# A convolution and two-layer MLP kernel: later weight loads, identity products at the start, and another order of VectorE and ScalarE work in the half-width steps

**Trace summary.** One profiled execution on the slowest core, in us unless ns is written; L12 is line 12 of the kernel. 1 busy time (PEld: TensorE's weight loads), 2 busy tenths in 40 slices (PEclk: granted clock), 3 DMA queues, 4 the chain that ended last, 5 costly groups with the idle time before them and its releaser, 6 DMA issues.

```text
span 1215.5 us, 25787 instructions
## 1 busy us (share of the span) xinstructions
PE 1185.0 (97%) x10556; PEld 1064.2 (88%) x10556; DVE 899.3 (74%) x987; ACT 679.8 (56%) x780; POOL 3.7 (0%) x11
## 2 busy tenths in 40 slices
PE   4989999999999999999999999999999999999998
PEld 4889789898898989889898898989889898898997
DVE  6769778786777868778786777868778786876564
ACT  5766454655555564554655555564555655555553
POOL 1000000000000000000000000000000000000000
PEclk9989999999999999999999999999999999999999
DMA  8311001000000100000000000100000000000000
GB/s 193 88 34 45 33 14 37 1 18 31 17 32 0 49 0 17 32 15 34 0 20 29 17 32 0 49 0 17 32 17 32 0 21 28 13 0 2 14 1 26
DMA packets 12958, 31.63 MB, mean 26 GB/s; under 512 B 1156, under 2 KB 7938, under 8 KB 12928
## 3 DMA queue, kind: packets, MB, share of 16 engines
q1 hardware_dynamic: 12928, 31.19, 8.3%
HBM read 24.89 MB, written 6.29 MB: 26 GB/s over the span
## 4 chain that ended last, share of the span: by engine, by line
PE 93%; DVE 3%; ACT 1%; DMA 1%; issue 1%; SPq 0%; ACTq 0%; DVEq 0%
PE h_ps L761 42%; PE y_ps L772 29%; PE y_ps L781 19%; PE y_ps L865 1%; DVE acc L494 1%; PE y_ps L876 1%; PE y_ps L866 1%; DMA stage<-in_moe_w_out_dram 1%; DMA outs<-in_x_dram 1%; ACT hid L346 1%; DVE hid L567 0%; DVE hid_lo L576 0%; DVE prod L516 0%; PE y_ps L880 0%; DVE win L547 0%
## 5 line engine op out<-in xcount | busy, mean ns | idle before, releaser
L761 PE MATMUL h_ps<-xt,win 64*128 64x512 f32 (+1 forms) x4860 | 1069.6, 380 | 0.4 <-DVE wout L547 0.4
L761 PEld LDWEIGHTS h_ps<-xt,win 64*128 64x128 f32 x4860 | 834.4, 186 | 45.5 <-DVE wout L547 0.6
L772 PE MATMUL y_ps<-hid_hi,wout 64*128 64x512 f32 (+1 forms) x2160 | 567.7, 382 | 1.1 <-ACT hid_hi L362 0.5
L576 DVE TENSOR_TENSOR hid_lo<-hid,hid_hi 128x1024 fp32r<-128x1024 f32 (+1 forms) x270 | 313.0, 1159 | 202.0 <-ACT hid_hi L362 188.3
L362 ACT ACTIVATE hid_hi<-hid 128x1024 fp32r<-128x1024 f32 (+1 forms) x250 | 260.1, 1040 | 341.7 <-DVE hid L567 147.3
L772 PEld LDWEIGHTS y_ps<-hid_hi,wout 64*128 64x128 f32 x2160 | 386.3, 186 | 25.1 <-issue 3.7
L781 PE MATMUL y_ps<-hid_lo,wout 64*128 64x512 f32 (+1 forms) x1080 | 330.1, 385 | 0.0
L772 PE MATMUL y_ps<-hid_lo,wout 64*128 64x512 f32 (+1 forms) x1080 | 323.9, 379 | 0.3 <-DVE hid_lo L576 0.2
L781 PE MATMUL y_ps<-hid_hi,wout 64*128 64x512 f32 (+1 forms) x1080 | 322.8, 379 | 0.0
L772 PEld LDWEIGHTS y_ps<-hid_lo,wout 64*128 64x128 f32 x1080 | 196.2, 186 | 11.5 <-DVE hid_lo L576 1.5
L781 PEld LDWEIGHTS y_ps<-hid_hi,wout 64*128 64x128 f32 x1080 | 196.4, 186 | 10.5
(11 more groups left out here) (65 smaller groups left out, 350.6 us busy)
## 6 DMA issues: line engine op xcount, KB each, us to landing
xwin<-in_x_dram SPq DMA_DIRECT2D x14, 960.0 KB
out_dram<-outs SPq DMA_DIRECT2D x15, 384.0 KB, 2.5
stage<-in_moe_w_out_dram SPq DMA_DIRECT2D x8, 384.0 KB, 6.2
stage<-in_moe_w_in_dram SPq DMA_DIRECT2D x4, 512.0 KB, 7.6
stage<-in_moe_w_in_dram SPq DMA_DIRECT2D x8, 256.0 KB, 7.0
wraw<-in_weight_gen_dram SPq DMA_DIRECT2D x16, 112.0 KB, 2.3
xwin<-in_x_dram SPq DMA_DIRECT2D x1, 768.0 KB
outs<-in_x_dram SPq DMA_DIRECT2D x2, 283.5 KB
```

Of the source, the lines that this page charges most:

```text
L576: dve.tensor_tensor(lo, hid[:, slot, :, 0:width], hi.bitcast(fp32), ALU.subtract).then_inc(lo_done, 1)
L761: return pe.matmul(h_ps[:, s % 2, t, 0:tokens.stop - tokens.start], win[layer][r, wn, cols], src[r, xn, tokens], start=bool(rows) and n in ...
L772: return pe.matmul(ps[:, 0, tokens], wout[layer][r, tile, w_cols], src, start=bool(rows) and s == 0 and n == 0, stop=not rows and s == STE ...
```

**Old kernel.**

| what | value |
|---|---|
| median of the timed runs | 1217.08 us (lowest 1214.31, highest 2356.81) |
| profiled execution | 1217.57 us, its span 1215.5 us |
| mean granted TensorE clock of the profiled execution | 0.994 |
| TensorE matmul busy | 1185.0 us (97%) |
| TensorE weight load busy | 1064.2 us (88%) |
| VectorE busy | 899.3 us (74%) |
| ScalarE busy | 679.8 us (56%) |
| chain that ended last | PE 93%, DVE 3%, ACT 1%, DMA 1%, issue 1% |

**Reference program.**

```python
def _attn_ref(x, weight_gen):              # x (2, 4096, 192), weight_gen (2, 4096, 8, 7), float32
    w = np.exp(weight_gen - np.max(weight_gen, axis=-1, keepdims=True))
    w = w / (np.sum(w, axis=-1, keepdims=True) + 1e-09)
    x_pad = np.concatenate([np.zeros((B, 6, D)), x], axis=1)
    idx = np.arange(S)[:, None] + np.arange(7)[None, :]
    x_unf = x_pad[:, idx, :].reshape(B, S, K, H, group)      # 8 heads of 24
    return np.einsum('bshk,bskhg->bshg', w, x_unf).reshape(B, S, D)

def _moe_ref(x, w_in, w_out):              # w_in (192, 2048), w_out (2048, 192)
    h = np.maximum(x @ w_in, 0.0)
    return h * h @ w_out

def _moe2_ref(x, w_in, w_out):             # moe2_w_in, moe2_w_out of the same shapes
    h = x @ w_in
    return (h * np.clip(h + 3.0, 0.0, 6.0) / 6.0) @ w_out

def reference(...):                        # 8192 tokens of 192 features
    x = _attn_ref(x, weight_gen).reshape(B * S, D)
    x = _moe_ref(x, moe_w_in, moe_w_out)
    return _moe2_ref(x, moe2_w_in, moe2_w_out)
```

**Modification.** The weight pieces are issued after the first rows of x have arrived. TensorE runs 30 products of the identity with itself once those rows are there. In the half-width steps the square is made by VectorE in g = 18 to 23 (in g = 20 to 31 before) and by ScalarE in the others. The taps of the first, second and third chunk, the splits of weight pieces on both engines, the softmax of the third chunk and the split of the first chunk's second-layer input are put into other steps.

```diff
--- before.py
+++ after.py
@@ -78,7 +78,9 @@
 
     HALVES = 4 * STEPS
     ALONE = HALVES + STEPS
-    SQUARES = 20
+
+    GATED = range(18, 3 * STEPS)
+    WARM = 30
 
     def first_step(i):
 
@@ -229,7 +231,13 @@
 
         def gated_value(g):
 
-            return g + 1 - SQUARES
+            if isinstance(g, int) and g < GATED.stop:
+                return g + 1 - GATED.start
+            return g + 1 - (HALVES - len(GATED))
+
+        def squared_value(g):
+
+            return g + 1 if g < GATED.start else g + 1 - len(GATED)
 
         block = ctx.enter_context(nc.Block())
 
@@ -279,6 +287,7 @@
 
             load_gates(0)
             load_first_half()
+            sp.wait_ge(x_own_loaded, 16)
             for n in range(3):
                 load_piece(n)
             load_second_half()
@@ -354,8 +363,8 @@
                 if own is None and (not isinstance(g, int) or g >= 2):
                     act.wait_ge(mm2_done, g - 1)
                 hi = hid_hi[:, slot, :, 0:width] if own is None else last_hi[own]
-                if isinstance(g, int) and g < SQUARES:
-                    act.wait_ge(squared, g + 1)
+                if isinstance(g, int) and g < HALVES and g not in GATED:
+                    act.wait_ge(squared, squared_value(g))
                     act.activation(hi, hid[:, slot, :, 0:width], ACT.Copy).then_inc(hi_done, 1)
                 else:
                     act.wait_ge(gated, gated_value(g))
@@ -379,9 +388,11 @@
                 act.activation(y_main[:, :], ps[:, 0, :], ACT.Copy).then_inc(y_copied, 1)
                 act.activation(y_cross[:, :], ps[REST:P, 1, :], ACT.Copy).then_inc(y_copied, 1)
 
-            def split_x2_hi(c, dst):
+            def split_x2_main_hi(c, dst):
                 act.wait_ge(y_copied, 2 * c + 2)
                 act.activation(dst[:, 0, :], y_main[:, :], ACT.Copy).then_inc(x2_hi, 1)
+
+            def split_x2_rest_hi(c, dst):
                 act.wait_ge(y_added, c + 1)
                 act.activation(dst[0:REST, 2, :], y_rest[:, :], ACT.Copy).then_inc(x2_hi, 1)
                 act.activation(dst[REST:P, 3, :], y_rest[:, :], ACT.Copy).then_inc(x2_dup, 1)
@@ -411,7 +422,8 @@
                         split_x1_hi(i + 1, xt[0], y1_ps)
                     relu(g0 + s, s // STEPS, s % 2)
                     if s == 1:
-                        split_x2_hi(i - 1, xt[1])
+                        split_x2_main_hi(i - 1, xt[1])
+                        split_x2_rest_hi(i - 1, xt[1])
                     if s == 2:
                         copy_o(i - 2, g0, y2_ps)
                     if s == 2 and prep:
@@ -421,7 +433,8 @@
                     if s == 10:
                         copy_y(i, g0 + STEPS, y1_ps)
                     if s == 12 and last:
-                        split_x2_hi(i, xt[0])
+                        split_x2_main_hi(i, xt[0])
+                        split_x2_rest_hi(i, xt[0])
                     if s in (9, 11) and isinstance(i, int) and i == 1:
                         split_piece(2 * PIECES + (s - 13) // 2)
                     hidden_hi(g0 + s, s % 2)
@@ -437,14 +450,16 @@
                 relu(g, 0, g % 2, HALF)
                 if g == 18:
                     copy_y(0, 2 * STEPS, y2_ps)
-                if g < SQUARES:
+                if g not in GATED:
                     square(g, g % 2, HALF)
                 if g == 6:
                     split_x1_hi(0, xt[1], y1_ps, 1)
                 if g == 14:
                     split_x1_hi(1, xt[0], y1_ps, 0)
-                if g == 19:
-                    split_x2_hi(0, xt[1])
+                if g == 20:
+                    split_x2_main_hi(0, xt[1])
+                if g == 21:
+                    split_x2_rest_hi(0, xt[1])
                 if g == 22:
                     split_x1_hi(1, xt[0], y2_ps, 1)
                 hidden_hi(g, g % 2, HALF)
@@ -452,10 +467,10 @@
                     split_piece((0, 1, 3, 5).index(g) + 4)
                 if g == 7:
                     exponentials(1)
-                if g == 23:
+                if g == 21:
                     exponentials(2)
-                if g in (20, 21, 24, 25, 26, 30):
-                    split_piece(PIECES + (20, 21, 24, 25, 26, 30).index(g))
+                if g in (10, 12, 24, 26, 28, 31):
+                    split_piece(PIECES + (10, 12, 24, 26, 28, 31).index(g))
             iteration(1, True, False)
             with act.Fori(2, CHUNKS - 1) as i:
                 iteration(i, True, False)
@@ -622,25 +637,19 @@
             split_x1_lo(0, xt[1], y1_ps, 0)
             for n in range(2, 5):
                 weight_lo(n)
-            taps(0, range(2), 1)
+            taps(0, range(3), 1)
             for g in range(HALVES):
-                if g >= SQUARES:
+                if g in GATED:
                     gate(g, 0, g % 2, HALF)
                 if g == 1:
-                    taps(0, [2], 1)
                     weight_lo(5)
-                if g == 2:
                     weight_lo(6)
                     weight_lo(7)
-                if g == 3:
-                    taps(0, [3], 1)
-                    weight_lo(8)
-                if g == 4:
-                    taps(0, [4], 1)
-                    weight_lo(9)
+                if 2 <= g < 5:
+                    taps(0, [g + 1], 1)
+                    weight_lo(g + 6)
                 if g == 5:
-                    weight_lo(10)
-                    taps(0, [5, 6], 1)
+                    taps(0, [6], 1)
                 if g == 6:
                     split_x1_lo(0, xt[1], y1_ps, 1)
                 if g == 7:
@@ -654,34 +663,40 @@
                 if 10 <= g < 14:
                     taps(1, [g - 7], 0)
                 if g == 14:
+                    taps(1, [0], 1)
                     split_x1_lo(1, xt[0], y1_ps, 0)
                 if g == 15:
-                    taps(1, [0, 1], 1)
-                if 16 <= g < 19:
-                    taps(1, [g - 14], 1)
-                if 20 <= g < 22:
-                    taps(1, [g - 15], 1)
+                    taps(1, [1, 2], 1)
+                if 16 <= g < 20:
+                    taps(1, [g - 13], 1)
+                if g == 20:
+                    softmax_shift(2)
                 if g == 22:
                     split_x1_lo(1, xt[0], y2_ps, 1)
+                    softmax_norm(2)
                 if g == 23:
-                    softmax_shift(2)
+                    weight_lo(len(LOWS))
                 if g == 24:
-                    softmax_norm(2)
-                if g in (25, 27):
-                    weight_lo(len(LOWS) + g - 25)
-                    weight_lo(len(LOWS) + g - 24)
-                if g in (26, 28):
-                    taps(2, [(g - 26) // 2])
+                    weight_lo(len(LOWS) + 1)
+                    taps(2, [0])
+                if g == 25:
+                    weight_lo(len(LOWS) + 2)
+                    weight_lo(len(LOWS) + 3)
+                if g in (26, 27):
+                    taps(2, [g - 25])
+                if g == 28:
+                    weight_lo(len(LOWS) + 4)
+                    weight_lo(len(LOWS) + 5)
                 if g == 29:
-                    weight_lo(len(LOWS) + 4)
+                    taps(2, [3])
                 if g == 30:
-                    taps(2, [2])
+                    weight_lo(len(LOWS) + 6)
                 if g == 31:
-                    weight_lo(len(LOWS) + 5)
+                    taps(2, [4])
                 hidden_lo(g, g % 2, HALF)
                 if g == 18:
                     add_y(0, y2_ps)
-                if g == 19:
+                if g == 21:
                     split_x2_lo(0, xt[1])
             for s in range(STEPS):
                 g = HALVES + s
@@ -689,21 +704,16 @@
                     split_x1_lo(2, xt[0], y1_ps)
                 gate(g, 1, g % 2)
                 if s == 0:
-                    taps(2, [3])
-                    weight_lo(len(LOWS) + 6)
+                    taps(2, [5])
                 if s == 1:
-                    taps(2, [4])
                     weight_lo(len(LOWS) + 7)
                 if s == 2:
+                    taps(2, [6])
+                if s == 3:
                     weight_lo(len(LOWS) + 8)
                     weight_lo(len(LOWS) + 9)
-                if s == 3:
-                    taps(2, [5])
-                    weight_lo(len(LOWS) + 10)
-                if s == 4:
-                    taps(2, [6])
-                if s == 5:
-                    weight_lo(len(LOWS) + 11)
+                if s in (4, 5):
+                    weight_lo(len(LOWS) + s + 6)
                 hidden_lo(g, g % 2)
                 if s == 2:
                     add_y(1, y1_ps)
@@ -917,6 +927,9 @@
                 return 1, g - HALVES, y2_ps, None
 
             pe.wait_ge(ident_ready, 2)
+            pe.wait_ge(x_own_loaded, 16)
+            for n in range(WARM):
+                pe.matmul(h_ps[:, 0, 0, 0:P], ident[:, :], ident[:, :], start=True, stop=True)
```

**Forecast.** TensorE was taken as busy and unchanged from 150 us on, so only its losses in the first 140 us could be won: 1217.1 - 5.5 - 4 - 0.5 = 1207 us, stated as 1208, range 1203 to 1214.

**Outcome.** The edit saved 0.89% of the run time.

The changed kernel takes 1205.28 us (median; 1202.53 to 1206.1) against 1216.3 us for the kernel before in the same comparison (the median of four executions, of which 1217.08 us, the figure of the table ahead, is one and an outlier of 2356.81 us another): ratio 0.9911, 95% interval 0.9887 to 0.9935. Measured again later on another chip it was 1205.7 against 1216.09 us, ratio 0.9916 (0.9902 to 0.993). So 10 to 11 us are gained, 0.9%.

A forecast was written before the change was run, and what follows sets the result against it.

The forecast's parts named there:

- about 7.4 us between 74 and 88 us: First lossy stretch: 110 records worth 6.6 us, so 7.4 lost, partly at clock 0.76; 5.5 us expected back.
- 4.8 us between 130 and 140 us: Second lossy stretch: 47 records worth 5.2 us, 4.8 lost at clock 0.83 while VectorE finishes taps; 4 us expected back.
- steps 24 to 31 give 0.5 us: From 88 to 110 us, 1.9 us lost; squares go to ScalarE, which becomes nearly full; about 0.5 us back.
- A reason that gained nothing: From 74 to 88 us, moving the x2 split off VectorE's list was one reason given for 5.5 us back.
- The forecast took the two together: Idle time and lower clock at the lossy places were counted as one loss, by matmul records per us.
- The start, put at zero, give or take 3 us: Start and early steps together: called uncertain, expected to change the time by 0, give or take 3 us.
- forecast balance of earlier taps against later weights: At the start, taps about 2 us earlier, against the second weight piece coming 1 to 2 us later.
- one of two outcomes: At the start, the thirty identity products may hold the clock, or run just before an idle stretch and lower it.
- a low part of weights, put ahead of the low half of step 1: In step 1, the third low part waits for a weight piece ahead of that step's own low half.
- the 3.9 us lost from 33 to 42 us stay there: Early steps: the 3.9 us lost from 33 to 42 us were expected to stay mostly lost.

**Why the prediction was right.**

The prediction was 1208 us, from 1203 to 1214, and a gain within 2%. The kernel measured 1205.28 us against 1216.3, 11 us less where 9 to 10 were forecast. The mechanism held at the places named; that the sum came so close is partly luck, since one term was about 1 us too large, two were too small by 0.5 and 0.8, and one of the reasons given gained nothing.

**The main cause.** The gain comes from the other order of VectorE and ScalarE work, which took away TensorE's waits for taps and the lower clock after them. With the new order alone, without the later weight loads and without the identity products, the kernel took 1204.99 us where the one before took 1217.09 on the same chip. In the profiles 10.3 us are gained from the ReLU of step 19 to that of step 38. Of these, 5.8 us lie in the two steps whose transposes waited for the last tap (5.64 to 3.22 us after step 22, 9.75 to 6.37 after step 37). The other 4.5 us lie in steps without such a wait; there, by the profiles, items in VectorE's and ScalarE's lists held the steps back.

**Which losses went.** It was argued that TensorE loses about 7.4 us between 74 and 88 us and 4.8 us between 130 and 140 us, and that 5.5 and 4 of them come back. By the starts of the ReLUs, steps 19 to 24 fell from 18.96 to 14.48 us (4.5 back, of 5.5 forecast) and steps 32 to 38 from 31.80 to 27.00 us (4.8 back, of 4 forecast). Another execution of the order of before took 18.03 and 33.19 us there, so each share is good to about 1 us. For the second place the cause is shown: with VectorE's third-chunk taps and second-layer low parts put back in their old steps, TensorE waited 2.8 us for the last tap again, ran at 0.55 to 0.59 of its clock afterwards, and the kernel took 1211.13 us instead of 1205.7.

**The squares.** It was forecast that steps 24 to 31 give 0.5 us although ScalarE becomes nearly full. They gave 1.0 (20.75 to 19.71 us), and ScalarE was busy 17.69 of 22 us there, so it had room. The squares on ScalarE are what lets the earlier taps fit: with them back on VectorE these steps took 22.05 us, 1.3 more than before the change, and the kernel 1210.04 us. What the squares on ScalarE would give in the order of before was not run.

**A reason that gained nothing.** The split of the first chunk's second-layer input was named among what fills VectorE's list from 74 to 88 us, and its move among what gives the 5.5 us back. Put back into its old step, all at once, it left the time at 1205.68 us and steps 19 to 24 at 14.37 us: steps 19 to 21 took 1.4 us more and steps 21 to 24 took 1.5 us less. So the split did cost time, but the change moved the cost within the full stretch. Only taking its low halves out of the stretch, to steps 25 and 26, gained there (13.20 us for 14.45). What is left as cause of the 4.5 us are the last taps of the second chunk, two steps earlier now, and two copies of weight pieces (1.04 us each) that ScalarE had to make ahead of the ReLUs of steps 21 and 22. In every profile of the changed order the transposes after step 22 no longer wait for a tap. The two were not separated by a run, so their shares stay open.

**Part of the waits' price was clock.** The forecast took the two together, by counting records. With identity products in the three waits of the kernel before, the clock stayed at 1.00 and the kernel took 1213.2 us instead of 1217.09, though VectorE was no faster. After step 22 the filled wait gave all that the earlier taps gave in that step (3.22 us in both, 5.64 before); after step 37 it gave 1.6 us, to 8.15, of the 3.4. The Trainium skill ("TensorE: Matmul & The Clock Gate", Part 1) says that the half rate is the default state and activity releases it; these runs agree, with 0.50 after the waits and 1.00 where they were filled.

**The start, put at zero, give or take 3 us.** Nothing beyond noise came from it, but not by the forecast balance of earlier taps against later weights. Both halves were wrong in size. The second tap came 0.6 us earlier on the mean, not 2. The second weight piece, put 1 to 2 us later, was copied 0.6 us earlier on the mean of all profiles (12.79 to 14.36 us for 13.71 to 14.66), though it was issued later. With the later loads alone the kernel took 1216.27 us against 1217.09, with the identity products alone 1216.85: these ended 2.15 us ahead of the first transposes, and the clock had fallen to 0.50 by the time of the first sums, as the prediction had it for one of two outcomes. The changed kernel itself had either outcome, 2.64 us for the first twenty sums in one execution and 4.15 in another. Seventeen products placed so that they ran up to the transposes did speed up these sums (2.63 us for 4.63), yet the kernel took 1203.86 us against 1203.79 without any. The ReLU of step 2 stands in ScalarE's list behind a weight piece whose issue waits for a staging buffer, which VectorE frees only behind the transposes; counted from the start of the first sums that ReLU came after 8.4 us with and without the products. And the products outlasted by 1.0 us the tap that the transposes wait for, which held back this chain. Products that end exactly with the tap were not timed alone.

**The new wait.** It was forecast that a low part of weights, put ahead of the low half of step 1, waits for a transfer. It does: VectorE stood still for 2.43 us, and TensorE was busy 0.32 of 2 us there. The other forecast, that the 3.9 us lost from 33 to 42 us stay there, was right in size and wrong in place: the wait of the transposes after step 6 went, and 2.3 us turned up between steps 1 and 6 (12.39 to 14.73 us). Net, steps 1 to 7 take 17.5 us for 18.45, and other executions of the order of before took 17.6 and 17.7. Moving the low part one step on took 1.5 us from them in the profile, but the kernel's 1205.22 us cannot be told from 1205.7.

**A version that beats both.** With that low part later, seventeen products behind the second tap, and the two low halves of the second-layer input in steps 25 and 26, the kernel took 1202.36 us against 1216.96 (ratio to the kernel before 0.9882, 0.9861 to 0.9903); steps 19 to 24 took 13.20 us for 14.45. That interval just touches the one of the changed kernel (0.9902 to 0.993), so the 3 us between them are likely, not certain. The profiles show 1.25 us of them in steps 19 to 24; where the others come from no run shows, and the products have no part in it that a run shows.

**What to carry to other kernels.**

When engines with fixed program order feed a full TensorE, count its records per us in the stretches of a few steps against an undisturbed stretch: that bounds what another order can win there, and here the forecast made from it came within about 1 us at each place. Price a wait twice, once for the idle time and once for the clock after it, but do not expect a faster clock to pay where a transfer is waited for right behind. Moving an item within a full stretch moves its price along; it has to leave the stretch. An item whose operand is still on its way belongs behind, never ahead of, the item of the same step that the busiest engine waits for.

**What the runs showed of the hardware.**

At the start the granted clock did not tell the pace of TensorE: it reads 1.00 from 15 to 23 us in the kernel before, where twenty sums took 4.63 us, as it does in the changed kernel's profile, where they took 2.64. The identity products of the changed kernel (two records each) ran at 7 records in one us and 12 in another, both at a reading of 1.00:

```profile
8.00:9.00 1.00, 1.00 (x7) 1.00 (x6) 0.56 (x2) 0.00 (x0) 0.00 (x0) 1.00 1.04 266
...
12.00:13.00 1.00, 1.00 (x12) 1.00 (x11) 0.97 (x3) 0.21 (x1) 0.00 (x0) 1.00 1.09 364
```

In the same kernel measured again the reading and the pace agree once the reading has changed (0.55 from 17 to 19 us, where twenty sums took 4.15 us). The Trainium skill ("TensorE: Matmul & The Clock Gate", Part 1, "Seeing it yourself") warns that recorded events of the gate have been unreliable, which fits.

The first transfers do not land at fixed times. Where the weight transfers were issued from 2.42 us on (four profiles), the second piece was copied between 13.71 and 14.66 us; where they were issued from 3.55 to 5.45 us on (ten others), between 12.79 and 14.36, and earliest where they were issued last. The first rows of x, issued at 1.20 us in each, let the products start between 4.02 and 5.56 us where they were what the products waited for. Step 7 starts up to 2 us apart in like kernels.
